# Gate logits, routing and scatters of a mixture-of-experts kernel, moved later within the group

**Trace summary.** How to read it: one execution, slowest core, us unless ns; L and a number is a source line. 1 busy time by engine, 2 the same in 40 slices (tenths; PEclk the granted TensorE clock), 3 DMA queues, 4 the chain that set the end, 5 groups by cost and what they waited for, 6 DMA issues and landing times.

```text
span 1182.7 us, 34192 instructions
## 1 busy us (share of the span) xinstructions
PE 1078.8 (91%) x11162; PEld 924.6 (78%) x11162; DVE 857.2 (72%) x1757; ACT 615.7 (52%) x1167; POOL 674.7 (57%) x493
## 2 busy tenths in 40 slices
PE   5666799998999989999998999999899999999995
PEld 2332488887888879788887888878788889989895
DVE  6899698796978969698796978969697543333331
ACT  6854545545455555546455465554644545445442
POOL 1035458486675857658485675847668474343343
PEclk9787899999999999999999999999999999999998
DMA  9997437647465572756758375673854767434422
GB/s 303 287 333 219 117 61 134 92 101 117 72 141 86 117 120 47 154 76 135 91 105 121 64 140 89 118 105 80 136 76 82 93 134 81 57 54 51 52 25 25
DMA packets 242443, 132.80 MB, mean 112 GB/s; under 512 B 173655, under 2 KB 234607, under 8 KB 240622
## 3 DMA queue, kind: packets, MB, share of 16 engines
q1 hardware_dynamic: 197262, 84.02, 32.5%
q0 software_dynamic: 45024, 46.59, 26.9%
HBM read 38.85 MB, written 59.63 MB: 83 GB/s over the span
## 4 chain that ended last, share of the span: by engine, by line
PE 55%; DVE 22%; ACT 7%; SPq 5%; DMA 5%; issue 3%; DVEq 1%; POOL 0%; ACTq 0%; PEldq 0%; POOLq 0%
PE psum L1145 9%; PE psum L1147 8%; PE psum L1148 8%; PE psum L1113 6%; PE psum L1116 6%; PE psum L1115 6%; PE psum L1114 6%; DVE hidden L916 5%; SPq L337 5%; DVE prod L680 4%; PE psum L1128 4%; ACT hidden L526 2%; DMA yT<-rows 2%; DMA yT<-st 2%; PE psum L1056 2%
## 5 line engine op out<-in xcount | busy, mean ns | idle before, releaser
L421 POOL DMA_INDIRECT out_rows<-late,xg x238 | 392.6, 1649 | 351.2 <-ACT late L548 179.7
L916 DVE SCALAR_TENSOR_TENSOR hidden<-psum,hidden 128x512 f16<-128x512 f32 x476 | 313.8, 685 | 258.7 <-ACT hidden L526 249.0
L526 ACT ACTIVATE hidden<-psum 128x512 f16<-128x512 f32 x476 | 271.2, 596 | 417.5 <-PE psum L1128 288.6
L1145 PE MATMUL psum<-w2s,hidden 128*128 x1904 | 471.0, 247 | 3.2 <-ACT late L548 3.0
L1147 PE MATMUL psum<-w2s,hidden 128*128 x1904 | 470.2, 247 | 0.0
L1148 PE MATMUL psum<-w2s,hidden 128*128 x1904 | 470.1, 247 | 0.0
L1113 PE MATMUL psum<-st,w1s 128*128 128x256 f16 x832 | 227.5, 273 | 0.3 <-issue 0.2
L1116 PE MATMUL psum<-st,w1s 128*128 128x256 f16 x832 | 227.3, 273 | 0.0
L1114 PE MATMUL psum<-st,w1s 128*128 128x256 f16 x832 | 227.2, 273 | 0.0
L1115 PE MATMUL psum<-st,w1s 128*128 128x256 f16 x832 | 227.2, 273 | 0.0
L1145 PEld LDWEIGHTS psum<-w2s,hidden 128*128 128x128 f16 x1904 | 186.5, 98 | 28.8 <-issue 24.1
(11 more groups left out here) (181 smaller groups left out, 1237.3 us busy)
## 6 DMA issues: line engine op xcount, KB each, us to landing
xb<-in_x SPq DMA_DIRECT2D x12, 1344.0 KB
out_rows<-pads SPq DMA_DIRECT2D x19, 576.0 KB, 7.9
st<-in_moe_w SPq DMA_DIRECT2D x5, 768.0 KB, 8.9
out_rows<-late,xg POOLq DMA_INDIRECT x238
wb<-in_weight_gen SPq DMA_DIRECT2D x14, 224.0 KB, 3.1
w2s<-in_moe_w SPq DMA_DIRECT2D x3, 768.0 KB, 13.0
xg<-sorted_rows SPq DMA_DIRECT2D x119, 10.0 KB, 3.0
sorted_rows<-pads SPq DMA_DIRECT2D x9, 202.0 KB
```

The source lines that it names most:

```text
L421: pool.indirect_dma_start(out=out, out_offset=bass.IndirectOffsetOnAxis(ap=xg[:, t % XB, s, E:E + 1].bitcast(I32), axis=0), in_=yo[t % NB] ...
L526: act.activation(hh[:, 2 * q:2 * q + 2, :].rearrange("p j t -> p (j t)"), psH[q][:, :], ACT.Relu).then_inc(hh_ready, 1)
L916: v.scalar_tensor_tensor(hl[:, hq, :].rearrange("p j t -> p (j t)"), psH[q][:, :], 0.0, hh[:, hq, :].rearrange("p j t -> p (j t)"), ALU.ma ...
L1145: nc.tensor.matmul(o, hh[:, j, hs], hi, start=(j == 0 and first), stop=False, skip_group_check=True)
```

**Starting point.**

| what | value |
|---|---|
| median of 3 runs | 1186.95 us (1183.28 to 1187.18) |
| the profiled execution, time / span | 1184.48 us / 1182.7 us |
| TensorE matmul busy | 1078.8 us (91%) |
| VectorE busy | 857.2 us (72%) |
| ScalarE busy | 615.7 us (52%) |
| GpSimd busy | 674.7 us (57%) |
| chain that ended last | PE 55%, DVE 22%, ACT 7%, SPq 5%, DMA 5% |

**Task.**

```python
# x (4, 3584, 192), weight_gen (4, 3584, 8, 7)
w = softmax(weight_gen, axis=-1)                      # 7 taps for each of 8 heads
out = einsum('bshk,bskhg->bshg', w, windows(x_pad))   # the 7 rows up to s
x = out.reshape(14336, 192)

noisy = x @ w_gate + log1p(exp(x @ w_noise)) * noise  # (14336, 8)
top2 = the two largest of each row; weights = softmax over these two
for e in range(8):                                    # w1 (8,192,1024), w2 (8,1024,192)
    for k in range(2):
        mask = top2[:, k] == e
        out[mask] += weight[mask, k] * (relu(x[mask] @ w1[e]) @ w2[e])
```

**Modification.** The logits of a chunk go from slots 28 to 31 of its own group to slots 30 and 31 and then 0 and 1 of the next. The routing goes from slots 0 to 7 to slots 2 to 11, in nine steps in place of seven: the second pick of a maximum and the step of the positions are each cut in two by a `yield`. ScalarE's part of the routing, the ranks and the counts move by two to three slots, and the scatters begin one tile later. The prologue calls the routing once more for each chunk, for the added step. No arithmetic changes.

```diff
-ROUTE_AT = (0, 1, 2, 3, 4, 6, 7)
-AT_EXP, AT_LN, AT_GATE, AT_RANKS, AT_COUNTS = 0, 2, 6, 7, 13
+ROUTE_AT = (2, 3, 4, 5, 6, 7, 9, 10, 11)
+AT_EXP, AT_LN, AT_GATE, AT_RANKS, AT_COUNTS = 2, 4, 9, 10, 16
 AT_HIGH, AT_LOW, AT_SHIFT, AT_EXPW, AT_SQUARES, AT_NORM = 23, 24, 25, 27, 29, 31
-AT_LOGITS = (28, 29, 30, 31)
-SEND_FROM, SEND_COLS = 1, 2
+AT_LOGITS = (30, 31, 0, 1)
+SEND_FROM, SEND_COLS = 2, 2
...
-                def pick(m, k):
+                def pick(m, k, halves):
                     ch.link(v.tensor_reduce(m[:, :], nl[:, :, :], AX.X, ALU.max))
                     ch.link(v.tensor_tensor(t0[:, :, :], nl[:, :, :], col(m[:, :]), ALU.is_equal))
+                    if halves:
+                        yield 0.9
...
-                pick(m1, k1)
+                yield from pick(m1, k1, False)
...
-                pick(m2, k2)
+                yield from pick(m2, k2, True)
...
-                yield 2.2
+                yield 1.3
...
                     dve.wait_ge(rows_ready, n * 4 + 3 + j)
+                yield 1.6
                 ch.link(v.tensor_reduce(msum[:, :], mask[:, :, :].rearrange("p c e -> p e c"), AX.X, ALU.add))
...
-                yield 2.4
+                yield 0.8
...
+            next(routing[0])
...
+            next(routing[1])
...
-                if n < CHUNKS and slot in AT_LOGITS:
-                    logits(n, AT_LOGITS.index(slot))
+                m = n - 1 if slot < SLOTS // 2 else n
+                if ALONE <= m < CHUNKS and slot in AT_LOGITS:
+                    logits(m, AT_LOGITS.index(slot))
```

**After the run.** New time over old: 1.0236, so slower.

The kernel after takes 1214.42 us (median of 4 runs, 1213.52 to 1217.27) beside 1187.07 us before: slower, ratio 1.0236, 95% interval 1.0202 to 1.0270. The profiled execution of the kernel after has a span of 1212.9 us, against 1182.7 us, 30.2 us more.

The account below looks back on a forecast made before the run. The prediction took TensorE to set the pace, a tile about every 8 us. About 44 us of new waits less 26 us for the logits and some 5 us at VectorE gave about 13 us slower: 1200 us, range 1168 to 1226.

Parts of the forecast that it names:

- Later logits remove nearly all of 26 us of waits: At the gate logits: two slots, about 4 us of TensorE work, exceed the longest wait of 2.8 us, removing nearly all 26 us.
- The scatters end later and hold back the next load, about 4 us for each group, 44 us: At group borders: scatters end near 779.4, the load goes out 6.3 us later, TensorE waits about 4 us, 11 times.
- The row at 780.75 us: In ScalarE's timeline before: taken as its use of the next group's first tile, wanted some 2 us earlier after the change.
- The estimate of 2 us for the landing of the last scatter: At the end of a group's scatters: they landed at most 3.65 us after 771.43; 2 us was taken.
- A stalled TensorE gives some 5 us back at VectorE: At the new waits: while TensorE is stalled, VectorE catches up, which takes some 5 us off the cost.
- the sum: Over the 11 groups: about 44 us of new waits, less 26 us and some 5 us, about 13 us slower.

**Why the prediction had the direction right and the size too small.**

**The main cause.** The kernel is slower because the scatters of each group begin, and so end, one tile later. The load of the next group's first tile waits for them, TensorE waits for that load at the group's border, and it then runs for some us at half its clock. The two parts of the change, measured one at a time:

| | scatters from the second tile of a group (as before) | from the third tile (as in the change) |
|---|---|---|
| logits and routing in the old slots | 1187.99 us | 1234.55 us |
| in the new slots | 1167.89 us | 1214.42 us |

Moving the scatters costs 46.6 us in the old slots and 46.5 us in the new. Moving logits and routing (with the split steps) gains 20.1 us either way. Together 26.4 us slower; 27.4 us was measured beside its own runs of before. The forecast had about 39 us for the first (44 us of waits less 5 us that VectorE would catch up) and a gain of 26 us for the second.

**"Later logits remove nearly all of 26 us of waits": right.** TensorE's waits for the transposed rows went from 26.2 to 2.4 us. With the scatters left where they were, the new slots alone took the kernel from 1187.99 to 1167.89 us. That is 20.1 us, less than the waits that went; 7.1 us of waits for the tile rows, which were not there before, stand against them. How much of it is the logits and how much the split of the routing was not tried.

**"The scatters end later and hold back the next load, about 4 us for each group, 44 us": right, and a little small.** Before, in the group that was read, the scatters ended at 771.43 us, the transposes at 774.25, and the load went out at 775.08, hidden behind the transposes. After, they ended at 796.61, the transposes at 794.34, and the load went out at 798.72, 2.1 us behind the last scatter. SyncE's waits for the scatters rose from 1.5 to 48.4 us and TensorE's new waits are 51.4 us in 12 times, 4.3 us each; the forecast had 11 times 4 us. (The row at 780.75 us that it took for ScalarE's use of the tile copies weights; the tile's own copy begins at 780.31 us, too small a difference to matter.) The estimate of 2 us for the landing of the last scatter held: in the chain of the kernel after it runs 2.68 us from its start, of which GpSimd is busy for 0.96. The Trainium skill ("Perfetto Trace Analysis", section "DMA Instruction — SWDGE (GPSIMD)") says that the profiled end of such an instruction is the end of making its descriptors, not of the transfer. The trace agrees: 1.7 us lie between the two here, 1.4 us at the border after.

**"A stalled TensorE gives some 5 us back at VectorE": 7.8 us here, but not by the stall alone.** TensorE's waits for VectorE's halves went from 10.1 to 2.3 us; with a second line that waits for the same halves (L1145 before, L1150 after), from 10.3 to 3.4. With the scatters put back alone they were 10.6 us, so the new slots did not remove them. With the scatters alone moved, in the old slots, they were 12.5 us, although TensorE stood 34.0 us for tile rows. So it took both parts of the change; why is open.

**The step that failed: the sum priced the new wait by its length alone.** By the terms that it had, the measured sum is 51.4 - 23.8 - 7.8 = 19.8 us, against the 13 us that were forecast: the wait alone was 7.4 us longer than the 44 us. The term that it did not have is what TensorE does behind a wait. Its matmuls, the same number, took 1089.2 us instead of 1078.8: 10.4 us more. 19.8 + 10.4 = 30.2 us, the difference of the two profiled spans (the medians differ by 27.4); the other waits changed by a few us that cancel. The moved scatters by themselves cost more of it: 15.1 us of busy time in the old slots (1078.8 to 1093.9) and in the new (1074.1 to 1089.2). The 10.4 us are what is left beside the 4.7 us by which the kernel with the new slots alone was below the kernel before; part of those may lie ahead of the groups, where the granted clock of the first 200 us was 0.87 before and 0.89 in that run. Not all matmuls became slower: behind the prologue the median one of the tile rows took 273 ns in the kernels before and after and in both of these runs. The granted clock (the number ahead of the last two) from 200 to 1130 us, in the kernel before, in the kernel after, and with the scatters put back alone:

```profile
200.00:1130.00 930.00, 892.30 (x9797) 793.66 (x9795) 677.95 (x1415) 480.73 (x973) 578.08 (x396) 0.99 0.59 96
200.00:1130.00 930.00, 874.75 (x9481) 780.83 (x9481) 669.72 (x1399) 462.68 (x943) 563.63 (x392) 0.97 0.57 95
200.00:1130.00 930.00, 909.93 (x10026) 812.26 (x10026) 685.90 (x1429) 487.33 (x995) 569.73 (x403) 1.00 0.60 97
```

The stretches of the kernel after show it: 92 matmuls in 7 us before a wait at a granted clock of 1.00, then 38 in 7 us behind it at 0.54. Matmul by matmul, in the chain of the kernel after at the next border (start, us, what):

```profile
802.86 0.28 PE psum L1118
...
803.69 0.11 PE psum L1120
803.80 0.21 PE psum L1121
...
807.21 0.11 PE psum L1120
```

TensorE begins at 802.86, soon with a matmul each 0.11 us, falls to one each 0.21 us at 803.80, already busy again, and is back at 0.11 at 807.21: 3.4 us at 1.2 GHz, which cost about half of that, an estimate from these rows. The waits did not all cost the same. Around the last of them, 1.8 us long, the granted clock of 30 us is 1.00, against 0.83 to 0.94 around the ten before it. The lowest, 0.83, is not at the longest wait (7.5 us, 0.89) but where a wait of 2.2 us for the logits' rows and one of 2.4 us for the tile rows stand close together. The Trainium skill ("TensorE: Matmul & The Clock Gate", section "HAM oscillation — how this bites in real kernels") describes a kernel that waits for a DMA before each block of matmuls and so begins each block at the lower clock. The trace agrees where the clock is 0.54 in the 7 us behind a wait; at the border above, the first matmuls still ran at the higher clock.

**What stays open.** Two waits at two places need not add; here they did (46.6 and 46.5 us), though TensorE's waits for tile rows were 17.4 us shorter where the logits' waits were still there. Why the sum comes out so even was not tried. The busy times and waits are those of one profiled execution of each kernel.

**What to carry to other kernels.**

When a change moves a producer later, look for every consumer of its last piece and take the margin from the trace: here the last scatter ended 2.8 us ahead of the transposes that hid it, some 1.7 us of landing not counted, and it was moved by 8 us. Price a new wait of TensorE at its length and the slower matmuls behind it: here the moved scatters took the waits from 7.1 to 51.4 us and added 15.1 us of busy time. Where parts of a change share only a slot number, move each one alone: one of these was worth 20 us, the other cost 46.

**What was not expected of the hardware.**

At the border above, the clock of TensorE fell not during the wait of 4.3 us but about 1 us after it had begun to work again (802.86 to 803.80 in the rows above). At the border before that one, behind a wait of 4.9 us, it was low from the first matmuls on (729.88, then 0.21 us each).

GpSimd has little room to catch up in this kernel. With the scatters of a group behind two tiles instead of four, eight at a time (1205.72 us), it came out of them with a backlog. Working that off with no scatters between, it began a new tile each 6.4 to 7.5 us (723.51, 730.59, 737.10, 743.46, 750.96 us), held by its own adds, while in the kernel before a tile came each 8.1 us (ScalarE's first halves of three tiles at 741.05, 749.15 and 757.25 us). The next series began 44.8 us behind the group's first load, against 35.3 us in the kernel after: 9.5 us later.
